# Second layer's output product by a seven-product block scheme, its weights staged through DRAM

### What is the reference?

```python
# first layer: x (2304 x 512), w1, w2, w3 (512 x 768), w_out (768 x 512)
h = np.maximum(np.maximum(x @ w1, x @ w2), x @ w3)
x = h @ w_out
# second layer: w_in (512 x 2048), w_out (2048 x 512), beta = 1
h = x @ w_in
g = np.where(h >= 1, h, np.where(h <= -1, 0.0, (h + 1) ** 2 / 4))
out = g @ w_out
```

### Which lines change?

The second layer takes 256 tokens at a time, nine blocks, and two feature tiles at a time, eight items a block. An item has 24 matmuls of 256 columns with w_in stationary. Its activation is a 2 x 2 matrix of blocks (two token tiles x two feature tiles), w_out's 256 x 512 part another one; the output comes from seven block products instead of eight, 21 matmuls of 256 columns, of sums and differences of the blocks. VectorE makes the four sums of the activation (S1 to S4) in each item; seven PSUM banks gather the seven products over the block, and ScalarE and VectorE combine them at its end. One bank is left for the products with w_in, after the first three items. GpSimd makes the four sums of w_out and both parts of all weights of the second layer, and stages them in DRAM while the first layer runs. The sums and blocks of w_out (8 pieces of 1.8 MB) are then loaded once, in the last block of the first layer and the first block of the second; w_in comes again in every block, through a ring of four tiles of 512 KB.

```diff
+    NSB = TOK // SBT
+    HD = DM // 2
+    NPAIR = NF2 // 2
+    ND = NSB * NPAIR
+    WIN = 2 * KT * P
+    WRING = 4
+    TCOLS = 7 * HD
+    XRING = 6
+    GA, GS = 3 * P, 7 * P
+    assert TOK % SBT == 0 and KT * BLK == XRING * SBT and U1 % 2 == 0
+    assert 2 * UNIT * (U2 - U1) >= 2 * WIN + 2 * TCOLS
...
-            g_hi = sb("g_hi", [P, 4, BLK], F32R, c=moe)
-            g_lo = sb("g_lo", [P, 4, BLK], F32R, c=moe)
-            ta = sb("ta", [P, BLK], c=moe)
-            tb = sb("tb", [P, BLK], c=moe)
-            tc = sb("tc", [P, BLK], c=moe)
-            o_sb = sb("o_sb", [P, 3, DM], c=moe)
+            g_hi = sb("g_hi", [P, 2, GS], F32R, c=moe)
+            g_lo = sb("g_lo", [P, 2, GS], F32R, c=moe)
+            ta = sb("ta", [P, 2 * SBT], c=moe)
+            tb = sb("tb", [P, 2 * SBT], c=moe)
+            tc = sb("tc", [P, 2 * SBT], c=moe)
+            acc_sb = sb("acc_sb", [P, 3 * HD], c=moe)
             w_all = sb("w_all", [P, 2 * U2 * UNIT], F32R, c=moe)
             w_hi, w_lo = w_all[:, 0:(2 * U2 - 1) * UNIT], w_all[:, UNIT:2 * U2 * UNIT]
             x_hi = sb("x_hi", [P, KT, BLK], F32R, c=moe)
             x_lo = sb("x_lo", [P, KT, BLK], F32R, c=moe)
...
+        raw_flat = raw[:, :, :].rearrange("p e c -> p (e c)")
+        o_sb = raw_flat[:, 0:2 * DM].rearrange("p (t c) -> p t c", t=2)
+        s_sub = raw_flat[:, 2 * DM:2 * DM + 4 * P].rearrange("p (s c) -> p s c", s=4)
+        u_sb = raw_flat[:, 2 * DM + 4 * P:2 * DM + 4 * P + HD]
+        win_st = w_all[:, 0:2 * WIN].rearrange("p (f c) -> p f c", f=2)
+        wt_st = w_all[:, 2 * WIN:2 * WIN + 2 * TCOLS]
...
         def wout_c(ft):
             return unit_at(2 * ft + 1) + KT * P
-        def win_d(ft, kt):
-            return unit_at(U1 + ft) + kt * P
-        def wout_d(ft):
-            return unit_at(U1 + ft) + KT * P
-        def n_bank(ft):
-            return ft % 4
+        def ring_at(k):
+            return k % WRING * WIN
+        def wt_at(j):
+            return 2 * WIN + 2 * WIN if j == 0 else 2 * U2 * UNIT - 2 * TCOLS * j
+        def c_freed(j):
+            return NF1 * (NBLK - 1) + min(j, NF1)
+        def x_slot(b, kt):
+            return (KT * b + kt) % XRING
+        def n_bank(n):
+            return n if n < 3 else 0
+        def x_cols(b):
+            return slice(b * SBT, (b + 1) * SBT)
+        B11, T2, B21, B22, T1, T3, T4 = range(7)
+        A11, A22, A12, S1, S2, S3, S4 = range(7)
+        PRODUCTS = ((3, A11, B11), (4, A12, B21), (5, S2, T2), (6, S3, T3), (7, S1, T1), (1, S4, B22), (2, A22, T4))
+        P1_BANK, P2_BANK, P6_BANK, P7_BANK, P5_BANK, P3_BANK = (bank for bank, _, _ in PRODUCTS[:6])
+        PIECES = {6: {5: 0, 7: 1, 9: 2, 11: 3}, 7: {13: 0, 14: 1, 15: 2, 16: 3}}
         H_BANK_C = [0, 1, 2]
         Y_BANK = 4
-        O_BANK = 4
         block = ctx.enter_context(nc.Block())
...
                     else:
                         a, b = contraction(moe_w3, ft), moe_w_out[ft * P:(ft + 1) * P, :]
                 else:
-                    ft = u - U1
-                    a, b = contraction(moe2_w_in, ft), moe2_w_out[ft * P:(ft + 1) * P, :]
-                dst = raw[:, e, 0:half].rearrange("p (c f) -> p c f", f=P)
+                    ft = (u - U1) // 2 * 2
+                    if u % 2 == 0:
+                        a, b = contraction(moe2_w_in, ft), contraction(moe2_w_in, ft + 1)
+                    else:
+                        a, b = moe2_w_out[ft * P:(ft + 1) * P, :], moe2_w_out[(ft + 1) * P:(ft + 2) * P, :]
+                dst = raw[:, e, 0:half]
+                if len(a.shape) == 3:
+                    dst = dst.rearrange("p (c f) -> p c f", f=P)
                 sp.dma_start(dst, a).then_inc(raw_in[e], 16)
                 dst = raw[:, e, half:UNIT]
                 if len(b.shape) == 3:
...
                             load_bias((i + 1) // B, h, t)
-            for u in range(EARLY, U1 + U2):
+            for u in range(EARLY, U1 + 2):
                 weights(u)
-            for t in range(TT):
-                sp.sem_inc(d_free[t], 16)
-            for b in range(NBLK):
-                for t in range(TT):
-                    sp.wait_ge(d_o_ok[t], b + 1)
-                    sp.dma_start(out[b * BLK + t * P:b * BLK + (t + 1) * P, :], o_sb[:, t, :]).then_inc(d_free[t], 16)
-            for t in range(TT):
-                sp.wait_ge(d_free[t], 16 * (NBLK + 1))
+            for j in range(NPAIR):
+                u = U1 + 2 * j
+                sp.wait_ge(w_ok, u + 1)
+                sp.dma_start(win_d[2 * j:2 * j + 2].rearrange("f p c -> p f c"),
+                             win_st.bitcast(F32)).then_inc(win_out, 16)
+                if j < NPAIR - 1:
+                    weights(u + 2)
+                sp.wait_ge(w_ok, u + 2)
+                sp.dma_start(wt_d[j], wt_st.bitcast(F32)).then_inc(wt_out, 16)
+                if j < NPAIR - 1:
+                    weights(u + 3)
+            def load_win(k):
+                if k >= WRING:
+                    sp.wait_ge(d_in, k - WRING + 1)
+                sp.dma_start(w_all[:, ring_at(k):ring_at(k) + WIN].bitcast(F32),
+                             win_d[k % NF2]).then_inc(win_in[k % WRING], 16)
+            def load_wt(j, piece, pieces):
+                n = 2 * TCOLS // pieces
+                at = wt_at(j) + piece * n
+                sp.dma_start(w_all[:, at:at + n].bitcast(F32),
+                             wt_d[j][:, piece * n:(piece + 1) * n]).then_inc(wt_in[j], 16)
+            sp.wait_ge(win_out, 16 * NPAIR)
+            sp.wait_ge(wt_out, 16 * NPAIR)
+            for m in range(WRING):
+                load_win(m)
+            load_wt(0, 0, 1)
+            for j in range(1, NPAIR - 2):
+                sp.wait_ge(c_item, c_freed(j))
+                load_wt(j, 0, 1)
+            sp.wait_ge(c_item, c_freed(NF1))
+            def store_out(b):
+                for t, done in ((1, 6), (0, 7)):
+                    sp.wait_ge(d_post, 7 * b + done)
+                    at = b * SBT + t * P
+                    sp.dma_start(out[at:at + P, :], o_sb[:, t, :]).then_inc(d_out, 16)
+            for m in range(WRING, NF2 * NSB):
+                load_win(m)
+                for j in (6, 7):
+                    if m in PIECES[j]:
+                        load_wt(j, PIECES[j][m], 4)
+                if m >= NF2 and m % NF2 == 10:
+                    store_out(m // NF2 - 1)
+            store_out(NSB - 1)
+            sp.wait_ge(d_out, 32 * NSB)
         @block.gpsimd
...
                 slot(w)
             pool.wait_ge(w_ok, 3)
-            for u in range(3, U1 + U2):
+            for u in range(3, U1):
                 low_weights(u)
+            def split_in(j):
+                half = UNIT // 2
+                x = raw[:, 0, :].rearrange("p (f c) -> p f c", f=2)
+                pool.wait_ge(raw_in[0], 32 * ((U1 + 2 * j) // 2 + 1))
+                if j:
+                    pool.wait_ge(win_out, 16 * j)
+                pool.tensor_scalar(win_st[:, :, 0:half], x, 1.0, 1.0, ALU.mult, ALU.mult).then_inc(win_hi, 1)
+                pool.wait_ge(win_hi, j + 1)
+                pool.tensor_tensor(win_st[:, :, half:2 * half], x, win_st[:, :, 0:half].bitcast(F32),
+                                   ALU.subtract).then_inc(w_ok, 1)
+            def split_out(j):
+                b11, b12 = raw[:, 1, 0:HD], raw[:, 1, HD:2 * HD]
+                b21, b22 = raw[:, 1, 2 * HD:3 * HD], raw[:, 1, 3 * HD:4 * HD]
+                t2 = b12
+                t1, t3, t4 = (acc_sb[:, i * HD:(i + 1) * HD] for i in range(3))
+                pool.wait_ge(raw_in[1], 32 * ((U1 + 2 * j) // 2 + 1))
+                if j:
+                    pool.wait_ge(w_ok, U1 + 2 * j)
+                pool.tensor_tensor(t1, b12, b11, ALU.subtract).then_inc(wt_pre, 1)
+                pool.tensor_tensor(t3, b22, b12, ALU.subtract).then_inc(wt_pre, 1)
+                pool.wait_ge(wt_pre, 4 * j + 2)
+                pool.tensor_tensor(t2, b22, t1, ALU.subtract).then_inc(wt_pre, 1)
+                pool.wait_ge(wt_pre, 4 * j + 3)
+                pool.tensor_tensor(t4, t2, b21, ALU.subtract).then_inc(wt_pre, 1)
+                pool.wait_ge(wt_pre, 4 * j + 4)
+                if j:
+                    pool.wait_ge(wt_out, 16 * j)
+                parts = ((B11, 4, raw[:, 1, :]), (T1, 3, acc_sb[:, :]))
+                for i, n, x in parts:
+                    last = pool.tensor_scalar(wt_st[:, i * HD:(i + n) * HD], x, 1.0, 1.0, ALU.mult, ALU.mult)
+                last.then_inc(wt_hi, 1)
+                pool.wait_ge(wt_hi, j + 1)
+                for i, n, x in parts:
+                    last = pool.tensor_tensor(wt_st[:, TCOLS + i * HD:TCOLS + (i + n) * HD], x,
+                                              wt_st[:, i * HD:(i + n) * HD].bitcast(F32), ALU.subtract)
+                last.then_inc(w_ok, 1)
+            for j in range(NPAIR):
+                split_in(j)
+                split_out(j)
...
-            def d_block(b, first, last):
```

(246 more changed lines are left out.)

55 lines of the change are left out of this document (26 added, 29 removed).

### What does the profiler show before the change?

One profiled execution on the slowest core, in us unless ns is written; L12 is line 12 of the kernel. 1 busy time (PEld: TensorE's weight loads), 2 busy tenths in 40 slices (PEclk: granted clock), 3 DMA queues, 4 the chain that ended last, 5 costly groups with the idle time before them and its releaser, 6 DMA issues.

```text
span 1022.6 us, 20413 instructions
## 1 busy us (share of the span) xinstructions
PE 1000.6 (98%) x7608; PEld 869.2 (85%) x7608; DVE 503.5 (49%) x1176; ACT 491.8 (48%) x1023; POOL 295.2 (29%) x506
## 2 busy tenths in 40 slices
PE   6979999999999999999999999999999999999998
PEld 3567777777767999999999999989989989899997
DVE  8956677667682231323232227754454444544543
ACT  8968778788792321212112225543343443433433
POOL 1058888888874700000000336600000000000000
PEclk9979999999999999999999999999999999999999
DMA  5982534425312400000000122200000000000000
GB/s 130 273 238 49 160 73 118 107 56 156 90 34 83 124 21 2 0 0 0 0 0 0 46 70 92 83 25 7 1 31 0 0 31 0 31 0 0 32 1 32
DMA packets 96043, 56.10 MB, mean 55 GB/s; under 512 B 64224, under 2 KB 81632, under 8 KB 95968
## 3 DMA queue, kind: packets, MB, share of 16 engines
q1 hardware_dynamic: 95872, 55.11, 19.2%
q10 hardware_dynamic: 96, 0.00, 0.0%
HBM read 39.46 MB, written 15.63 MB: 54 GB/s over the span
## 4 chain that ended last, share of the span: by engine, by line
PE 74%; DVE 0%; issue 0%; ACT 0%; ACTq 0%; DVEq 0%
PE ps L1088 42%; PE ps L1147 20%; PE ps L1115 7%; PE ps L1039 2%; PE ps L979 2%; PE ps L1000 1%; PE ps L1014 0%; PE ps L953 0%; DVE s_sb L798 0%; DVE p_t L812 0%; ACT o_sb L749 0%; DVE xT L819 0%; ACT ta L695 0%; ACTq L81 0%; DVE row_min L798 0%
## 5 line engine op out<-in xcount | busy, mean ns | idle before, releaser
L1088 PE MATMUL ps<-x_hi,w_all 128*128 128x384 f32 x1632 | 438.0, 336 | 1.2 <-ACT ta L695 1.2
L1088 PEld LDWEIGHTS ps<-x_hi,w_all 128*128 128x128 f32 x1632 | 297.1, 188 | 7.2 <-DVE xT L819 1.7
L1088 PE MATMUL ps<-x_lo,w_all 128*128 128x384 f32 x816 | 273.3, 335 | 0.0
L1147 PE MATMUL ps<-w_all,g_hi 128*128 128x512 f32 x576 | 179.7, 393 | 0.0
L1088 PEld LDWEIGHTS ps<-x_lo,w_all 128*128 128x128 f32 x816 | 153.2, 188 | 3.9
L540 POOL TENSOR_TENSOR w_all<-raw,w_all 128x256 fp32r<-128x256 f32 x100 | 77.6, 809 | 272.6 <-ACT w_all L669 272.6
L798 DVE CUSTOM_DVE_ANT_0 s_sb<-ps,bias_h 128x576 f32<-128x576 f32 (+1 forms) x160 | 114.9, 754 | 73.5 <-PE ps L979 55.0
L520 POOL TENSOR_SCALAR probs<-probs,row_inv 128x576 f32<-128x576 f32 (+1 forms) x160 | 120.8, 766 | 19.8 <-DVE row_inv L828 18.9
L1147 PEld LDWEIGHTS ps<-w_all,g_hi 128*128 128x128 f32 x576 | 106.3, 188 | 19.2 <-issue 1.2
L604 ACT ACTIVATE probs<-s_sb,row_min 128x576 f32<-128x576 f32 (+1 forms) x160 | 122.2, 769 | 0.8 <-DVE row_min L798 0.8
L1147 PE MATMUL ps<-w_all,g_lo 128*128 128x512 f32 x288 | 113.9, 396 | 0.0
(11 more groups left out here) (85 smaller groups left out, 1367.7 us busy)
## 6 DMA issues: line engine op xcount, KB each, us to landing
bias_scratch<-p_t SPq DMA_DIRECT2D x36, 296.0 KB, 4.7
raw<-in_moe_w_out SPq DMA_DIRECT2D x22, 256.0 KB, 3.1
bias_h<-bias_scratch SPq DMA_DIRECT2D x16, 288.0 KB, 4.2
raw<-in_moe_w SPq DMA_DIRECT2D x18, 256.0 KB, 3.1
out<-o_sb SPq DMA_DIRECT2D x18, 256.0 KB, 2.1
q_in<-in_q SPq DMA_DIRECT2D x32, 128.0 KB, 2.4
bias_h<-bias_scratch SPq DMA_DIRECT2D x16, 256.0 KB, 3.4
v_in<-in_v SPq DMA_DIRECT2D x32, 128.0 KB, 2.4
```

What stands on the lines that cost most here:

```text
L1088: last = pe.matmul(ps[:, bank, 0:BLK], w[:, at:at + P], x[:, kt, :], start=(kt == 0 and n == 0), stop=(kt == KT - 1 and n == 2))
L1147: last = pe.matmul(ps[:, O_BANK + t, :], g[:, ft % 4, t * P:(t + 1) * P], w[:, wout_d(ft):wout_d(ft) + DM], start=(opens and i == 0), stop ...
```

### How long did it take before?

| | |
|---|---|
| time, median of 3 (lowest to highest) | 1025.53 us (1025.21 to 1026.66) |
| profiled execution: time, span | 1024.44 us, 1022.6 us |
| PE busy | 1000.6 us, 98% of the span |
| DVE, ACT, POOL busy | 503.5, 491.8, 295.2 us |
| granted TensorE clock, mean | 0.994 of full speed |
| largest share in the chain that ended last | PE L1088 42%, PE L1147 20% |
| HBM read, written | 39.46 MB, 15.63 MB |

### What did the forecast say?

TensorE was taken to bound the second layer. From 1025.5 us, 24 us less for the matmuls and 8 us back for the end, first items and VectorE gave about 1009 us, 80% range 1000 to 1046.

### What happened to the run time?

Run time went down by 0.56%.

The changed kernel takes 1019.56 us (median of 4 runs, 1017.78 to 1020.13) against 1026.01 us (1025.21 to 1026.66) for the kernel before beside it: ratio 0.9944, 95% interval 0.9932 to 0.9956, faster by 0.6%. I had forecast 1009 us, 1000 to 1046. The direction and the range hold; the gain is 6.5 us where I had 16.5, so the size is wrong. Compared again on another chip the ratio was 0.9956 (0.994 to 0.9972). The profiled executions are 4.3 us apart, 1024.44 us before and 1020.09 us after (spans 1022.6 and 1018.3 us).

What follows compares the result with a forecast made beforehand.

Steps and rivals of the forecast that it cites:

- The distance of two matmuls of 256 columns: Second layer, TensorE: 3240 matmuls about 116.5 ns apart, together 377 us against 402 us before, 24 us less.
- The three widths of the prediction: Matmuls of 384 columns (172.7 ns), 512 (234 ns) and the attention's 288-column pairs (130 ns): 0.45 to 0.46 ns a column.
- GpSimd's staging is hidden under the first layer: GpSimd's staging of the second layer's weights, some 130 us, was to fit under the first layer.
- The first items of the second layer cost 2 us: Start of the second layer, where the last staged weights load beside the ring: about 2 us taken back.
- VectorE holds the product bank for 4 us in all: Second layer's single product bank: VectorE nearly 5 us with waits per 5.24 us item, block-end sums 3 us; about 4 us lost.
- the 5.24 of the prediction: Forecast length in us of one item of the second layer.
- The longer end costs 2 us: Kernel's end: combining seven products and an activation chain of some 5.5 us behind the last item, about 2 us taken back.
- The ring at 200 GB/s should hold: w_in loads in the second layer: 1 MB an item, 200 GB/s, against 273 already moved in the trace.
- The way to the other side, weight loads that keep the distance above 130 ns: Second layer, 1224 more weight loads: distance not under 130 ns, layer 421 us, kernel 1053 us; chance of slower 0.21.

Runs made afterwards that it cites:

- moving the loads: Changed kernel with subtractions in pieces and late bank wait (1013.46 us), plus w_out's sixth piece in four parts behind w_in tiles 6 to 9, later pieces shifted: 1013.29 us.

### Why the size of the gain was wrong

The change makes the kernel faster because TensorE bounds it throughout and the output product has fewer columns to stream: 21 matmuls of 256 columns in place of 12 of 512. With 12 of 512 put back into the new structure (two small losses mended in it) the kernel took 1029.1 us, with the 21 of 256 1013.5 us. That is the main cause of the measured gain. The prediction had this mechanism and the direction right and the gain 10 us too large, 16.5 against 6.5.

- **The distance of two matmuls of 256 columns.** The prediction took it from three widths as proportional, "At 0.455 ns a column each takes about 116.5 ns, together 377 us". This is the term that failed. The trace has 120.0 ns, 388.8 us in all: 11 us more, and 13.7 us won instead of 24. With widths from 128 to 320 tried in one kernel, the distance was 146, 120.0, 111.8 and 111.8 ns at 320, 256, 192 and 128 columns: from 256 to 384, the columns at 2.4 GHz and a fixed 13 ns. The three widths of the prediction only looked proportional: 512 columns cost 231 ns, 18 ns over their 213, for a reason that no run looked for, 384 are 13 ns over, and 288 are 10 ns over, but as pairs on half the rows, which is another case. That hid that the excess does not shrink with the width. (Two smaller slips: read by starts, the 384 columns of the first layer are 173.3 ns and the 512 are 231, not 172.7 and 234; and 402 less 377 is 25, not 24.) Cutting 384-column blocks to 256 therefore costs 1728 x 120.0 = 207.4 us where the products took 1152 x 175.8 = 202.5 us, and only the output product gains, 1512 x 120.0 = 181.4 us instead of 864 x 231 = 199.6 us.
- **GpSimd's staging is hidden under the first layer.** The prediction counted its length, some 130 us (129.7 us busy in the trace), and found room, which is right; that it would slow VectorE there was not thought of. VectorE's subtractions with both inputs in SBUF waited behind single GpSimd operations of up to 2.5 us, TensorE waited 1.8 us for four of them, and its clock fell to half for some 3.6 us: 3.8 us lost. With GpSimd's subtractions cut in pieces of 256 columns the wait and the fall went, and the kernel took 1017.0 us instead of 1019.6.
- **The first items of the second layer cost 2 us.** They cost 5.5 us: 1.2 us for the ring behind the last 1.8 MB load, which was foreseen, and 2.4 us for a bank wait placed ahead of seven products of which only the last needs it, with a clock of 0.90 over these 17 us. With that wait moved the second layer took 3.6 us less, 391.2 instead of 394.8 (the kernel took 1014.9 us instead of 1019.6, to which a first layer in which the clock did not fall adds its share).
- **VectorE holds the product bank for 4 us in all.** It did not: TensorE never waits for it in the steady part. The estimate of VectorE's chain, nearly 5 us an item, was a little high: it takes 4.64 us where nothing holds it, in an item of 5.40. The room is still small: one more operation of 0.69 us an item made the kernel 13 us longer, so that some 0.5 us an item are spare on average, with the sums at the blocks' ends counted. With the larger distance of the matmuls the item was 0.16 us longer than the 5.24 of the prediction, which is part of that room.
- **The longer end costs 2 us.** The end behind the last matmul is 4.55 us, before 4.87: the block's combination is mostly done while the last products still run. The last item's activation chain is hidden but for a wait of 0.2 us for g_lo, 0.5 us with what follows it.
- **The ring at 200 GB/s should hold.** It does, at 206 GB/s; without the loads after the first block the count stayed at 836 matmuls in 100 us.
- **The way to the other side, weight loads that keep the distance above 130 ns.** There is a floor, but at 112 ns, under the 120.0; that the loads make it is likely and not shown.

By spans, -24 + 8 = -16 us forecast, +10.3 for the distance, +3.8 for the first layer, +3.5 for the first items, -4 for VectorE, -1.8 for the end makes -4.2 us, where the profiled executions differ by 4.3. So part of the error was hidden: the 5.8 us charged for VectorE and the end and not paid made up for most of the 7.3 us lost unforeseen in the first layer and the first items. That the time lay in 1000 to 1046 us owes much to the width of that range, which reached up to the rival with slow weight loads. The time of the changed kernel varies more than that of the one before (1017.46 to 1023.63 against 1024.05 to 1025.83 us on one chip), and its longer executions have the lower mean clock: 0.988 to 0.990 in the three above 1020 us, 0.993 to 0.995 in the three below 1019. After a short wait the clock falls in some executions and not in others: a wait of 1.5 us near 460 us in a kernel with the same first layer left it at 1.00, one of 1.8 us was followed by 0.91 over 20 us.

### What carries over to other kernels?

- A scheme that saves multiplications is priced by start-to-start distances at its own tile width, not by columns: here 7/8 of the columns of the output product cost 181.4 of 199.6 us, 91%, and the smaller blocks that it asks for took back 4.9 us in the other product. Measure the distance at the new width first; it has a fixed part and a floor.
- Work moved to GpSimd "under" another stage must be looked at for what it does to VectorE there. Short operations let VectorE in between: pieces of 256 columns gave back about 3 us and cost only time of GpSimd off the path (142 us busy instead of 130).
- A wait for several banks belongs before the product that uses each bank, and after one wait is taken out the next in line shows what was really won: moving it gained 3.6 us, moving the loads nothing.

### What did the runs show of the hardware?

- With float32 operands and 128 x 128 weights for each matmul, the distance of starts was 173.3 ns at 384 columns, 146 at 320, 120 at 256 and 111.8 at both 192 and 128. In a steady mix, 512 columns took 229 to 231 ns. Right behind 512-column matmuls one of 128 columns was followed after 60 ns, so the 111.8 ns are a limit of the sustained stream.
- The 384-column matmuls of the kernel before stood 173.3 ns apart in the first layer and about 175.8 ns in the second (799.88 to 801.99 us holds twelve), with the same shape and at full clock in both. I have no cause for it.
- A VectorE subtraction of 384 columns with both inputs in SBUF took up to 2.7 us beside a GpSimd subtraction of 1024 columns, five times its 0.56 us, and ended 0.4 us after GpSimd's operation, while the operations that read one input from PSUM kept their 0.56 us.
- 206 GB/s of DMA into SBUF through the whole second layer changed nothing in the distance of the matmuls. The DMA queue moved 359 GB/s over the 17 us in which the last weights and the ring's first loads overlap.
